# Attention and a softplus network: one after the other, or side by side in slots of 256 tokens

## The edit

The attention's two sequences are taken together: chunk p of both is pair p, and there are six. The work of a pair is cut into 24 stages. The softplus network no longer runs in blocks of 512 tokens but on the 256 tokens of a pair, in 16 tiles of 128 hidden units, so that there are 6 x 16 = 96 tiles, each in a slot of its own. A list of slots goes from -24 to the last tile, and every engine follows it in the same order, without loops: in the slot of softplus tile g, TensorE issues the first layer of tile g, then the second layer of tile g - 3, and then the attention products that belong to this slot. Pair p's stages lie in the 24 slots ahead of its first softplus tile; those of pair 0 stand alone, those of the other pairs lie in slots that also have a softplus tile, and with 24 stages for 16 slots, two pairs have stages in 8 of each 16. All softplus weights stay in a ring of 16 pieces. The high part of the softplus activation remains on ScalarE, and its low part goes to GpSimd; the high part of the weights goes from GpSimd to ScalarE. Sums of the softplus outputs stay in PSUM over all 16 tiles (`o_s`). The experts keep blocks of 512 tokens and their 96 tiles; their probabilities are normalised once, in a small tile, and read back from memory. In the attention, some passes are merged, and cumulative decays are carried by other means. A slow path for extreme decays moves behind the main work, and does not run on these inputs.

The diff, cut to its core:

```diff
-TB = 512
-NTB = TOK // TB
-CPB = TB // P
-LAG = 3
+PAIRS = CB
+PT = B * P
+SF = NS1 * NF
+S_TILES = PAIRS * SF
+TB = 512
+NTB = TOK // TB
+E_TILES = NE * NTB * NF
+TILES = S_TILES + E_TILES
+LAG = 3
+LEAD = 24
+SPAN = 24
+NH = 3
+NG = 4
+RING = 16
...
+def piece_slot(j):
+
+    if j < 3:
+        return j - LEAD
+    if j < 6:
+        return j - 3 + 9 - LEAD
+    if j < RING:
+        return j - RING
+    e, f = divmod(j - RING, NF)
...
-        def pipeline(eng, period):
...
-            def token_blocks(eng, token_block):
...
+        def parts(p):
+            return ((slice(0, 1), 1), (slice(1, 2), 2)) if p == 0 else ((slice(0, 2), p + 2),)
+        def stages_at(g):
+
+            return [(p, g - (SF * p - LEAD)) for p in range(PAIRS) if 0 <= g - (SF * p - LEAD) < SPAN]
...
+            def lo_of(g):
+                pool.wait_ge(g_hi, g + 1)
+                pool.tensor_tensor(gl[:, g % NG, :], sp[:, g % NH, :], gh[:, g % NG, :].bitcast(F32),
+                                   ALU.subtract).then_inc(g_lo, 1)
...
+            def hi_of(g):
+                act.wait_ge(h_read, g + 1)
+                if g >= NG:
+                    act.wait_ge(o_done, g - NG + 1)
+                act.copy(gh[:, g % NG, :], sp[:, g % NH, :]).then_inc(g_hi, 1)
...
+            for g in range(-LEAD, TILES):
+                if 0 < g <= S_TILES:
+                    hi_of(g - 1)
+                if g > SF and g % SF == LAG and g <= S_TILES + LAG:
+                    p = g // SF - 1
+                    act.wait_ge(o_done, (p + 1) * SF)
+                    act.copy(xh[:, :, p * PT:(p + 1) * PT], rows(o_s[:, 0:KC * PT])).then_inc(x2_hi, 1)
+                if g >= S_TILES:
+                    act.wait_ge(h_ready, g + 1)
+                    if g - NG >= S_TILES:
+                        act.wait_ge(o_done, g - NG + 1)
+                    act.activation(geh[:, g % NG, :], h_bank[g % NH][:], ACT.Relu).then_inc(g_hi, 1)
+                for p, s in stages_at(g):
+                    attention(p, s)
+                for j in PIECES_AT.get(g, ()):
+                    hi_piece(j)
+                if 0 <= g < S_TILES:
+                    act.wait_ge(e_in, g + 1)
+                    act.activation(sp[:, g % NH, :], sp[:, g % NH, :], ACT.Exp).then_inc(e_exp, 1)
+                    act.wait_ge(e_exp, g + 1)
+                    act.activation(sp[:, g % NH, :], sp[:, g % NH, :], ACT.Ln, bias=one).then_inc(e_log, 1)
...
+            def minus_abs(g):
+                dve.wait_ge(h_ready, g + 1)
+                if g >= NH:
+                    dve.wait_ge(g_lo, g - NH + 1)
+                dve.tensor_scalar(sp[:, g % NH, :].bitcast(U32), h_bank[g % NH][:, 0:PT].bitcast(U32), 0x80000000, None,
+                                  ALU.bitwise_or).then_inc(e_in, 1)
+
+            def add_relu(g):
+                dve.wait_ge(e_log, g + 1)
+                dve.scalar_tensor_tensor(sp[:, g % NH, :], h_bank[g % NH][:, 0:PT], 0.0, sp[:, g % NH, :], ALU.max,
+                                         ALU.add).then_inc(h_read, 1)
+
...
+            for g in range(-LEAD, TILES):
+                if 0 < g <= S_TILES:
+                    add_relu(g - 1)
+                if g > SF and g % SF == LAG and g <= S_TILES + LAG:
+                    p = g // SF - 1
+                    dve.wait_ge(x2_hi, p + 1)
+                    cols = slice(p * PT, (p + 1) * PT)
+                    dve.tensor_tensor(xl[:, :, cols], rows(o_s[:, 0:KC * PT]), xh[:, :, cols].bitcast(F32),
+                                      ALU.subtract).then_inc(x2_lo, 1)
+                for p, s in stages_at(g):
+                    attention(p, s)
+                if 0 <= g < S_TILES:
+                    minus_abs(g)
...
+                if s in (14, 18):
+                    c = (s - 14) // 4
+                    n = 2 * p + c + 1
+                    for hh in range(2):
+                        wait(pe, f"qt{hh}", n)
+                        wait(pe, f"kt{hh}", n)
+                        for h in range(4):
+                            mm = pe.matmul(x_bank[2 - 2 * hh][:, h * P:(h + 1) * P], kt[:, 4 * hh + h, :],
+                                           qt[:, 4 * hh + h, :], start=True, stop=True)
+                        mm.then_inc(done[f"a{hh}"], 1)
+                if s in (15, 19):
+                    c = (s - 15) // 4
+                    n = 2 * p + c + 1
+                    if p == 0:
+                        landed(pe, "ld_v", p, slice(c, c + 1))
+                    else:
+                        landed(pe, "ld_v", p, slice(0, 2))
+                        wait(pe, "state", n - 2)
+                    if p:
+                        for h in range(H):
+                            e = slice(h * D, (h + 1) * D)
+                            pe.matmul(x_bank[1][:, e], qt[:, h, :], state[:, c, e], start=h == 0, stop=False,
+                                      skip_group_check=True)
+                    for h in range(H):
+                        e = slice(h * D, (h + 1) * D)
+                        if h % 4 == 0:
+                            wait(pe, f"am{h // 4}", n)
+                        mm = pe.matmul(x_bank[1][:, e], am[:, h, :], b_v[:, c, e], start=p == 0 and h == 0,
+                                       stop=h == H - 1, skip_group_check=True)
+                    mm.then_inc(done["y"], 1)
+                    if p + 1 < PAIRS:
+                        for h in range(H):
+                            e = slice(h * D, (h + 1) * D)
+                            mm = pe.matmul(x_bank[2][0:2 * D, e], kp[:, c, h, :, :].rearrange("p r d -> p (r d)"),
+                                           b_v[:, c, e], start=True, stop=True)
+                        mm.then_inc(done["kv"], 1)
+
...
+            def hidden(g):
+                if g < S_TILES:
+                    p, f = divmod(g, SF)
+                    j, cols, n = f, slice(p * PT, (p + 1) * PT), PT
+                    if f == 0:
+                        wait(pe, "xl", 2 * p + 2)
+                    if p == 0:
+                        pe.wait_ge(w_lo, j + 1)
+                else:
+                    e, tb, f = expert_of(g)
+                    j, cols, n = RING + e * NF + f, slice(tb * TB, (tb + 1) * TB), TB
+                    if e == 0 and f == 0:
+                        pe.wait_ge(x2_lo, 2 * tb + 2)
+                    if tb == 0:
+                        pe.wait_ge(w_lo, j + 1)
+                if g - NH >= S_TILES:
+                    pe.wait_ge(ge_lo, g - NH - S_TILES + 1)
+                elif g >= NH:
+                    pe.wait_ge(h_read, g - NH + 1)
+                w_h, w_l = first_of(wh, j), first_of(wl, j)
+                dst = h_bank[g % NH][:, 0:n]
+                for k in range(KC):
+                    pe.matmul(dst, w_l[:, k, :], xh[:, k, cols], start=k == 0, stop=False)
+                    pe.matmul(dst, w_h[:, k, :], xl[:, k, cols], start=False, stop=False)
+                    mm = pe.matmul(dst, w_h[:, k, :], xh[:, k, cols], start=False, stop=k == KC - 1)
+                mm.then_inc(h_ready, 1)
+
+            def outputs(g):
+                if g < S_TILES:
+                    p, f = divmod(g, SF)
+                    j, n_f = f, SF
+                    g_h, g_l = gh[:, g % NG, :], gl[:, g % NG, :]
+                    dst = [o_s[:, i * PT:(i + 1) * PT] for i in range(KC)]
+                    first = (True, False, True)
+                    if f == 0 and p:
+                        pe.wait_ge(x2_lo, p)
+                else:
+                    e, tb, f = expert_of(g)
+                    j, n_f = RING + e * NF + f, NF
+                    g_h, g_l = geh[:, g % NG, :], gel[:, g % NG, :]
+                    dst = [x_bank[i][:] for i in range(KC)]
+                    first = (True, True, True)
+                w_h, w_l = second_of(wh, j), second_of(wl, j)
+                pe.wait_ge(g_hi, g + 1)
+                for i in range(KC):
+                    if f == 0 and g > S_TILES:
+                        pe.wait_ge(o_read, (e * NTB + tb - 1) * KC + i + 1)
+                    pe.matmul(dst[i], w_l[:, i * P:(i + 1) * P], g_h, start=f == 0 and first[i], stop=False,
+                              skip_group_check=True)
+                for i in range(KC):
+                    pe.matmul(dst[i], w_h[:, i * P:(i + 1) * P], g_h, start=False, stop=False, skip_group_check=True)
+                if g < S_TILES:
+                    pe.wait_ge(g_lo, g + 1)
+                else:
+                    pe.wait_ge(ge_lo, g - S_TILES + 1)
+                for i in range(KC):
+                    mm = pe.matmul(dst[i], w_h[:, i * P:(i + 1) * P], g_l, start=False, stop=f == n_f - 1,
+                                   skip_group_check=True)
+                mm.then_inc(o_done, 1)
+
...
+            for g in range(-LEAD, TILES):
+                ahead = 0 < g < S_TILES and g % SF == LAG + 1
+                if g >= 0 and not ahead:
+                    hidden(g)
```

(167 more changed lines are left out.)

1353 lines of the change are left out of this document (627 added, 726 removed).

## What the kernel has to compute

```python
def _attn_ref(q, k, v, a_re, a_im):
    mag = np.sqrt(a_re * a_re + a_im * a_im)
    scale = np.minimum(mag, 0.999) / (mag + 1e-06)
    a_re_n, a_im_n = (a_re * scale, a_im * scale)
    ...
    for t in range(S):
        ar, ai = (a_re_n[:, :, t, :, None], a_im_n[:, :, t, :, None])
        new_re = ar * S_re - ai * S_im
        new_im = ar * S_im + ai * S_re
        kv = np.einsum('bhd,bhe->bhde', k[:, :, t], v[:, :, t])
        S_re, S_im = (new_re + kv, new_im)
        y[:, :, t] = np.einsum('bhd,bhde->bhe', q[:, :, t], S_re)

def _moe_ref(x, w_in, w_out):
    h = x @ w_in
    g = np.maximum(h, 0.0) + np.log1p(np.exp(-np.abs(h)))
    return g @ w_out

def _moe2_ref(x, domain_probs, w1, w2):
    p = domain_probs / (domain_probs.sum(-1, keepdims=True) + 1e-09)
    for e in range(E):
        h = np.maximum(x @ w1[e], 0.0)
        out += p[:, e:e + 1] * (h @ w2[e])
    return out
```

## The kernel as it stood

| | before |
|---|---|
| time, median of 3 runs | 846.11 us (845.89 to 848.02) |
| the profiled execution | 849.79 us, its span 848.1 us |
| TensorE matmul (PE) busy | 786.7 us, 93% |
| VectorE (DVE) busy | 417.4 us, 49% |
| ScalarE (ACT) busy | 290.7 us, 34% |
| GpSimd (POOL) busy | 337.2 us, 40% |
| granted TensorE clock, 0 to 30 us | 1.00 |
| the same, 120 to 180 us | 0.64 |
| the same, 300 us to the end | 1.00 |

### Its profile

How to read it: one execution, slowest core, us unless ns; L and a number is a source line. 1 busy time by engine, 2 the same in 40 slices (tenths; PEclk the granted TensorE clock), 3 DMA queues, 4 the chain that set the end, 5 groups by cost and what they waited for, 6 DMA issues and landing times.

```text
span 848.1 us, 10474 instructions
## 1 busy us (share of the span) xinstructions
PE 786.7 (93%) x3636; PEld 655.8 (77%) x3636; DVE 417.4 (49%) x624; ACT 290.7 (34%) x487; POOL 337.2 (40%) x275
## 2 busy tenths in 40 slices
PE   0489888899989999999999999999999999999998
PEld 0278778789968888788888888888888888888886
DVE  4989998988635757656553212122122122121222
ACT  5666655656334444345442111111111111111110
POOL 1665565445237173490005063361452442620210
PEclk9976775756769999999999999999999999999999
DMA  3222311230022211131001020120110201000111
GB/s 90 75 60 67 109 60 59 59 91 29 19 81 95 75 49 49 33 94 37 0 0 38 13 63 12 50 62 14 49 37 26 63 24 39 12 13 0 50 32 54
DMA packets 22627, 39.94 MB, mean 47 GB/s; under 512 B 2880, under 2 KB 10688, under 8 KB 22592
## 3 DMA queue, kind: packets, MB, share of 16 engines
q1 hardware_dynamic: 20768, 33.20, 13.0%
q0 software_dynamic: 1824, 6.29, 2.3%
HBM read 37.10 MB, written 2.36 MB: 47 GB/s over the span
## 4 chain that ended last, share of the span: by engine, by line
PE 70%; DVE 1%; issue 0%; DVEq 0%
PE h_bank L911 12%; PE h_bank L913 12%; PE h_bank L912 12%; PE o_bank L962 11%; PE o_bank L957 11%; PE o_bank L959 11%; PE o_bank L913 0%; PE o_bank L911 0%; PE o_bank L912 0%; DVE gl L845 0%; DVE acc L859 0%; DVE yo L903 0%; DVE acc L905 0%; DVE sp L833 0%; DVE gf L839 0%
## 5 line engine op out<-in xcount | busy, mean ns | idle before, releaser
L888 DVE SCALAR_TENSOR_TENSOR gl<-h_bank,gh 128x512 fp32r<-128x512 f32 x96 | 66.4, 692 | 294.8 <-ACT gh L811 294.8
L911 PE MATMUL h_bank<-xh,wl 128*128 (+1 forms) x432 | 171.8, 398 | 3.5 <-DVE ones L823 3.5
L811 ACT ACTIVATE gh<-h_bank 128x512 fp32r<-128x512 f32 x96 | 57.5, 599 | 337.0 <-PE h_bank L913 337.0
L913 PE MATMUL h_bank<-xh,wh 128*128 (+1 forms) x432 | 171.0, 396 | 0.0
L912 PE MATMUL h_bank<-xl,wh 128*128 (+1 forms) x432 | 170.2, 394 | 0.0
L957 PE MATMUL o_bank<-gh,wl 128*128 128x512 f32 x423 | 120.1, 392 | 0.0
L959 PE MATMUL o_bank<-gh,wh 128*128 128x512 f32 x423 | 120.1, 392 | 0.0
L962 PE MATMUL o_bank<-gl,wh 128*128 128x512 f32 x423 | 119.6, 391 | 0.2 <-DVE gl L845 0.2
L140 POOL TENSOR_TENSOR wl<-stg,wh 128x512 f32 (+1 forms) x72 | 96.6, 1341 | 9.6 <-POOL wh L137 7.6
L911 PEld LDWEIGHTS h_bank<-xh,wl 128*128 128x128 f32 x432 | 81.5, 189 | 22.4 <-issue 3.8
L913 PEld LDWEIGHTS h_bank<-xh,wh 128*128 128x128 f32 x432 | 81.5, 189 | 20.0
(11 more groups left out here) (107 smaller groups left out, 1010.5 us busy)
## 6 DMA issues: line engine op xcount, KB each, us to landing
stg<-weights SPq DMA_DIRECT2D x72, 256.0 KB, 2.7
dpe<-dp POOLq DMA_DIRECT2D x15, 256.0 KB, 3.6
t_ar<-re_rows SPq DMA_DIRECT2D x12, 192.0 KB, 2.4
t_ai<-im_rows SPq DMA_DIRECT2D x12, 192.0 KB, 2.5
t_q<-q_rows SPq DMA_DIRECT2D x12, 192.0 KB, 3.6
t_k<-k_rows SPq DMA_DIRECT2D x12, 192.0 KB, 3.7
t_v<-v_rows SPq DMA_DIRECT2D x12, 192.0 KB, 2.6
yo<-dp POOLq DMA_DIRECT2D x3, 768.0 KB, 4.8
```

The lines of the kernel that those rows point to most:

```text
L811: act.activation(gh[:, f % NH, :], h_bank[f % NH][:], ACT.Relu).then_inc(g_hi, 1)
L888: dve.scalar_tensor_tensor(gl[:, f % NH, :], h_bank[f % NH][:], 0.0, gh[:, f % NH, :].bitcast(F32), ALU.max, ALU.subtract).then_inc(g_read ...
L911: pe.matmul(dst, wt_l, in_h, start=start, stop=False)
L913: return pe.matmul(dst, wt_h, in_h, start=False, stop=stop)
```

## Timing with the edit

Run time went up by 9.1%.

The kernel became slower: 923.84 us (923.20 to 923.96), against 846.00 us before (845.47 to 848.02). The ratio is 1.0914, with a 95% interval of 1.0895 to 1.0933.

A forecast was written before the change was run, and what follows sets the result against it. It took three closely loaded engines, not fully overlapping, to set the softplus periods, and TensorE the experts. First pair 65, five periods 290, last slots 38 and experts with start and end 410 gave 803 us, range 760 to 850.

The forecast's parts named there:

- the first pair, which cannot hide: Attention of the first chunk pair, ahead of any softplus tile: a chain of about 65 us that nothing hides.
- five periods with attention: Softplus tiles with the other five pairs' attention filling gaps beside them: 58 us each, 290 us in all.
- the last 16 slots: The final softplus tiles, after the five periods at 58 us each: 38 us.
- experts, start and end: The 1728 expert matmuls, left as they are, take 398 us; with start and end about 410 us.
- the period: 16 slots of softplus tiles and attention: three engines close in load, not overlapping fully, so 58 us, not 50.
- attention products: Attention matmuls on TensorE within 16 slots: about 14 us.
- softplus matmuls: Softplus matmuls on TensorE within 16 slots: 36 us.
- A 256-column matmul: Softplus matmul on TensorE: about 125 ns, half of 230 and a little fixed cost; narrower tiles cost 17 us.
- The way to a loss that the prediction named: Slots pace at their slowest inter-engine chain, clock near 0.64 to 0.73: 70 us periods, about 865 us; slower 0.19.

## Afterwards

### Why the prediction was wrong

It forecast 803 us and a gain; 923.84 us and a loss of 78 us were measured. Term by term, with the measured times read from the profile after:

| term | forecast | measured |
|---|---|---|
| the first pair, which cannot hide | 65 us | 80.5 us to the first softplus pass |
| five periods with attention | 290 us | 401.9 us (80.5 to 482.4): four of 84 us, the last 64 us |
| the last 16 slots | 38 us | 35.6 us |
| experts, start and end | 410 us | 403.3 us (518.0 to 921.3) |

**The step that failed is the period.** The prediction added up what each engine is busy in 16 slots (50 us on TensorE, 42 on VectorE, about as much on ScalarE) and took 58 us, on the ground that engines in a fixed order "will not overlap fully". It was 84.5 us in four of the five. Two of the busy times were about right: VectorE was busy 39 us and ScalarE 43 us. TensorE's was not: it was busy 63 us, already more than the 58. Of these, 25 us were attention products, for which the prediction had put 14 and named no row, and 38 us were softplus matmuls only, for which it had put 36; the granted clock was 0.84 on average. The attention before the change had kept TensorE busy for 190 of its 247.3 us, 32 us for each pair of chunks, at a granted clock of 0.74. The larger error, 21 of the 26.5 us, was to take the largest busy time, and a margin, for the length of the period.

**The main cause: the softplus tiles as a whole were not hidden beside the attention; their time was added to it.** With 90 of the 96 tiles left out, a pair of chunks took 47.9 us instead of 84.5, and the experts began at 326.8 us instead of 519.2. So the 90 tiles cost 192.4 us side by side with the attention, where the whole softplus network had cost 194.7 us behind it. The 16 tiles of a period take 35.6 us where there is no attention; at that rate 90 tiles by themselves take 200 us. Beside the attention, 15 tiles made a period 36.5 us longer. What was gained by the new arrangement is therefore nothing, and what is left is its price: the attention in pairs, with six tiles beside it, needed 326.8 us where the attention alone had needed 247.3 us to the first softplus pass. These two differences, +79.5 us and -2.3 us, are the 77.2 us by which the experts began later. About 13 of the 79.5 us are the six tiles, an estimate from the 2.16 us of a tile's matmuls.

**What keeps the tiles from being hidden.** In a slot, VectorE and ScalarE hand one tile back and forth: minus the absolute value, exp, log, adding the relu, 1.79 us in slots without attention, and both take up the attention of the next slot only then. VectorE waited 158 us for the log in all. With the softplus passes beside the attention, and 90 tiles' matmuls left out, the period was 78.5 us, 30.6 us over the attention alone, which is 2.0 us for each of the 15 tiles; with the matmuls alone it was 66.5 us, 18.6 us over. So the passes are the larger part. At most about 7 of the 30.6 us, an estimate, are slower attention products: their busy time in a period rose from 25.2 to 32.6 us in that run, where the granted clock was 0.56. That leaves 1.5 to 2.0 us for a tile, against the 1.79 us of the round trip: little of it is hidden, if any. TensorE's tile work is the smaller part, and nearly half of its 32 us (15 x 2.16) is hidden. The 18.6 us may be about 3 us too high, as they are read from the longer of two runs.

**It is not one misplaced pass.** Moving the last three passes of a tile behind the attention of the next slot cut VectorE's wait for the log between 100 and 480 us from 125.0 to 7.5 us and brought the kernel to 886.88 us, 37 us less, and the period to 76.5 us, still 28.6 us over the attention alone. VectorE then waited more for TensorE's attention products (45.5 and 35.7 us, from 35.9 and 24.7), for the first layer of the next tile (19.7 us) and for ScalarE. Putting the attention products ahead of the tile matmuls on TensorE made it 942.22 us; both together 890.04 us. My reading, which is argued from the traces and not isolated: each engine follows the slots strictly, and a tile can run ahead by no more than three banks; so a slot lasts as long as the longest chain through it, and stages that load TensorE (scores, outputs) fall in other slots than those that load VectorE and ScalarE (decays, phases). The Trainium skill, "TensorE: Matmul & The Clock Gate", in the section on the array's architectural detail, says that ScalarE and VectorE take their queues strictly first in, first out. The trace agrees: in two successive slots (334.96 and 336.74 us) VectorE stood idle for 1.02 us ahead of the relu addition, and let no later pass by.

**Why the attention in pairs is itself longer** was not tested, although these 79.5 us are as much as the whole loss against the kernel before. Where they lie, the traces say: the step towards the tangent started once a chunk in the old pipeline, from its third to its twelfth chunk here:

```profile
44.93 1.23 DVE L435 TENSOR_TENSOR t<-t_ai,t 128x384 f32<-128x384 f32 x1
...
208.65 0.56 DVE L435 TENSOR_TENSOR t<-t_ai,t 128x384 f32<-128x384 f32 x1
```

That is 18.2 us for a chunk and 36.4 us for two, against 47.9 us for a pair with next to nothing beside it. The difference of 11.5 us makes some 46 us in four full periods, with their one tile each; the rest lies at the two ends. The old pipeline had VectorE busy 154 of 180 us (60 to 240 us); the new order with next to nothing beside it 92 of 143 us (120.4 to 263.8 us), with one pair in flight in half of the slots.

**The first pair was 15 us too short.** The first tile matmul did start at 67.0 us, close to the forecast; but VectorE's first softplus pass comes behind the second pair's stages in that slot, and began at 80.6 us.

**What held.** A 256-column matmul was put at 125 ns and started every 120 ns at full clock, so the narrow tile as such cost next to nothing. The experts were as long as forecast. The way to a loss that the prediction named, a slot that goes at the pace of the chain between engines and a period of 70 us, was nearest to what the runs show, with too small a period; the clock, which it gave as a part of it, fell less than feared, to 0.80 to 0.88 in these periods. The Trainium skill, "TensorE: Matmul & The Clock Gate", "What's actually happening", says that the clock follows how busy TensorE has lately been. The runs agree: over three periods the granted clock was 0.91 with the tile matmuls beside the attention, 0.75 with the attention alone, and 0.56 where the softplus passes spread the same attention products over a longer time.

### What to carry to other kernels

Busy times of several engines in a common period bound it only from below, and each of them needs a row of its own (the attention products, put at 14 us, took 25): when work of two kinds is interleaved in one fixed order on every engine, ask for each slot which chain goes through several engines, and add these chains up before hoping that they overlap. Leaving out one kind of work at a time tells quickly whether anything is hidden: here 90 tiles cost 192.4 us beside the attention and the whole network 194.7 us behind it. A wait taken away by changing the order alone may come back on another engine, and only the period says how much was gained.

### What was not expected of the hardware

With the softplus passes alone beside the attention, TensorE had less to do than in the full kernel, and its granted clock fell to 0.56, from 0.80 to 0.88 in the periods of the full kernel: leaving out matmuls made those that stayed slower. The attention products, the same in number, kept TensorE busy for 32.6 us a period instead of 25.2 us. With the passes left out as well, the clock was 0.75, and they took 25.2 us.
